# Combinations of x spread over five breaks of VectorE, and the first two blocks' weights split during attention

## What was changed

Five things are changed. The combinations of x for the next pair (`make_t1`, `make_t2`, `make_t4`) are cut at other places and start one block earlier, in all five blocks of a pair, and two of the remainders (`rest_t`) stand ahead of the first corner sums of a block. ScalarE rounds T1 one block earlier. The weights `a` and `b` of quads 0 and 1 are loaded from the 10th and 12th unit of attention on, and summed, rounded and split during attention; for that the two output-weight blocks of `first_w` lie in the `WO` parts of both weight slots, which adds one piece to the first split. The output weights of quads 0, 1 and 2 are loaded and rounded later than before. In the second layer the last piece of `w2` is rounded in step 2 and no longer in step 3.

```diff
--- before.py
+++ after.py
@@ -205,9 +205,12 @@
             if start < SLOT:
                 assert start + n <= SLOT
                 return w[:, T_ODD, half, start:start + n]
-            return w[:, W_ODD, half, S4 + start - SLOT:S4 + start - SLOT + n]
-
-        FIRST_CUTS = (0, PW, 2 * PW, 3 * PW, 4 * PW, SLOT, PPG1 * PW)
+            slot, at = (W_EVEN, W_ODD)[(start - SLOT) // D], WO + (start - SLOT) % D
+            assert at + n <= SLOT
+            return w[:, slot, half, at:at + n]
+
+        FIRST_CUTS = (0, PW, 2 * PW, 3 * PW, 4 * PW, SLOT, SLOT + D, PPG1 * PW)
+        FIRSTS = len(FIRST_CUTS) - 1
 
         def w_slot(n):
             return (W_EVEN, W_ODD)[n % 2]
@@ -250,11 +253,11 @@
             return tensor[:, slot2(fp), half, i * PW:(i + 1) * PW]
 
 
-        LEAD_SPLIT = {2: (0, 1), 3: (2, 3), 4: (4, 5)}
+        LEAD_SPLIT = {2: (0, 1), 3: (2, 3), 4: (4, 5, 6)}
         X2_AT = {2 * BPP: 0, 2 * BPP + 1: 1, 2 * BPP + 2: 2, 2 * BPP + 3: 3}
 
         def order_of_sums(n):
-            return {0: 0, 1: 2, 2: 1}.get(n, n - 1 if n % 2 == 0 else n + 1 if n + 1 < QUADS else n)
+            return {0: 0, 1: 1, 2: 2}.get(n, n - 1 if n % 2 == 0 else n + 1 if n + 1 < QUADS else n)
 
         def hidden(step):
             return ps[:, 2 * (step % 2):2 * (step % 2) + 2, 0:TILE]
@@ -340,9 +343,10 @@
             for unit in range(2 * RING, UNITS):
                 load_v(unit - RING)
                 load_qk(unit)
-            load_ab(0)
-            load_wo(0)
-            load_ab(1)
+                if unit == 10:
+                    load_ab(0)
+                if unit == 12:
+                    load_ab(1)
             sp.dma_start(coef[:, 0:4], a.partition_broadcast(P)).then_inc(coef_loaded, 16)
             sp.dma_start(coef[:, 4:6], b.partition_broadcast(P)).then_inc(coef_loaded, 16)
             for unit in range(UNITS - RING, UNITS):
@@ -350,7 +354,6 @@
 
             sp.wait_ge(av_done, UNITS)
             load_ab(2)
-            load_wo(2)
             for blk in range(BLOCKS):
                 if blk > 0:
                     sp.wait_ge(p3_done, 2 * blk)
@@ -358,6 +361,7 @@
                     sp.wait_ge(sum_done1, DC * 2 * blk)
                 else:
                     sp.wait_ge(out_done, G1)
+                    load_wo(0)
                 load_wo(2 * blk + 1)
                 if 2 * blk + 4 < QUADS:
                     sp.wait_ge(ws_ready, 3 * (2 * blk + 3))
@@ -365,6 +369,9 @@
                 if 0 < blk < BLOCKS - 1:
                     sp.wait_ge(wo_ready, 2 * blk + 1)
                     load_wo(2 * blk + 2)
+                if blk == 0:
+                    sp.wait_ge(wo_hi_done, 1)
+                    load_wo(2)
                 if blk == 2 * BPP:
                     sp.wait_ge(p3_done, 2 * QPP)
                     for i in range(PPF2):
@@ -406,8 +413,6 @@
             def sums(n):
 
                 pool.wait_ge(ab_loaded[n % 2], 32 * (n // 2 + 1))
-                if n == 1:
-                    pool.wait_ge(out_done, G1)
                 half = lambda at: raw_w(n, at, at + HALF)
                 nc.gpsimd.tensor_tensor(half(S1), half(S3), half(A22), ALU.add).then_inc(s1_done, 1)
                 pool.wait_ge(s1_done, order_of_sums(n) + 1)
@@ -462,24 +467,25 @@
                 pool.wait_ge(t_hi_done, T_OPS * pair + T_ORDER.index(i) + 1)
                 nc.gpsimd.tensor_tensor(lo, raw, hi, ALU.subtract).then_inc(t_ready, 1)
 
-            for i in range(PPG1):
+            for i in range(FIRSTS):
                 rest_first(i)
             make_t1(0)
             make_t2(0)
             make_t4(0)
             sums(0)
+            sums(1)
             for i in T_ORDER:
                 rest_t(0, i)
             rest_ws(0)
-            rest_wo(0)
+            rest_ws(1)
             sums(2)
             for blk in range(BLOCKS):
-                sums(2 * blk + 1)
-                rest_ws(2 * blk + 1)
+                if blk > 0:
+                    sums(2 * blk + 1)
+                    rest_ws(2 * blk + 1)
                 if blk < BLOCKS - 1:
                     rest_ws(2 * blk + 2)
-                if blk > 0:
-                    rest_wo(2 * blk)
+                rest_wo(2 * blk)
                 rest_wo(2 * blk + 1)
                 if 2 * blk + 4 < QUADS:
                     sums(2 * blk + 4)
@@ -699,7 +705,7 @@
                                          for c in range(DC)])
                     last.then_inc(ab_done, 1)
                 else:
-                    pe.wait_ge(w_ready, PPG1)
+                    pe.wait_ge(w_ready, FIRSTS)
                     pe.wait_ge(g_ready, G1 * t + G1)
                     for c in range(DC):
                         if last and c == 2:
@@ -807,7 +813,7 @@
                 def split_first():
                     for n in LEAD_SPLIT.get(i, ()):
                         at, to = FIRST_CUTS[n], FIRST_CUTS[n + 1]
-                        act.wait_ge(raw1_loaded[n], 16)
+                        act.wait_ge(raw1_loaded[min(n, PPG1 - 1)], 16)
                         nc.scalar.copy(first_w(HI, at, to - at), y_flat[:, at:to]).then_inc(w_hi_done, 1)
 
                 def copy_qk():
@@ -858,9 +864,9 @@
 
             def round_wo(n):
                 act.wait_ge(wo_loaded[n % 2], 16 * (n // 2 + 1))
-                if n == 1:
+                if n < 2:
                     act.wait_ge(out_done, G1)
-                elif n >= 2:
+                else:
                     act.wait_ge(sum_done1, DC * 2 * (n // 2))
                 nc.scalar.copy(w[:, w_slot(n), HI, WO:SLOT], raw_w(n, WO, SLOT)).then_inc(wo_hi_done, 1)
 
@@ -871,7 +877,7 @@
 
             def round_t(pair, i):
                 raw, hi, lo = t_parts(pair, i)
-                act.wait_ge(t_made, T_MAKES * pair + (T_MAKES if i == T4 else 6))
+                act.wait_ge(t_made, T_MAKES * pair + {T1: 3, T2: 6, T3: 6, T4: T_MAKES}[i])
                 nc.scalar.copy(hi, raw).then_inc(t_hi_done, 1)
 
             nc.scalar.preload_act_table_set("natural_log_exp_and_others")
@@ -898,18 +904,21 @@
                 for r in range(2 * RING):
                     attention(2 * j + (LEAD + r) // RING, (LEAD + r) % RING, {0, 1, 2, 3})
                     merged_block(2 * j + r // UPT, r % UPT)
-                    if j == 1 and r == 4:
+                    if j == 1 and r == 3:
                         round_t(0, T1)
                         round_t(0, T2)
-                    if j == 1 and r == 5:
+                    if j == 1 and r == 4:
                         round_t(0, T3)
                         round_t(0, T4)
+                    if j == 1 and r == 5:
+                        round_w(0, 0)
+                        round_w(0, 1)
             for r, stages in enumerate(({0, 1, 2, 3}, {1, 2, 3}, {2, 3})):
                 attention((TAIL + r) // RING, (TAIL + r) % RING, stages)
                 merged_block(MERGED - 1, r, True)
-                round_w(0, r)
-                if r == 2:
-                    round_wo(0)
+                if r == 0:
+                    round_w(0, 2)
+                round_w(1, r)
 
             def step1(kk):
                 act.wait_ge(ab_done, kk + 1)
@@ -963,16 +972,19 @@
                     round_g(n - 1, 1)
                 copy_p7(n)
                 copy_u2(n)
-                round_w(n + 1, 0)
+                if blk > 0:
+                    round_w(n + 1, 0)
                 pair, part = blk // BPP + 1, blk % BPP
+                if pair < PAIRS and part == 2:
+                    round_t(pair, T1)
                 if pair < PAIRS and part == 3:
-                    round_t(pair, T1)
                     round_t(pair, T2)
                     round_t(pair, T3)
                 if pair < PAIRS and part == 4:
                     round_t(pair, T4)
-                round_w(n + 1, 1)
-                round_w(n + 1, 2)
+                if blk > 0:
+                    round_w(n + 1, 1)
+                    round_w(n + 1, 2)
                 if blk in X2_AT:
                     round_x2(X2_AT[blk])
                 if blk > 2 * BPP:
@@ -983,8 +995,7 @@
                         round_w(n + 2, i)
                 round_g(n, 1)
                 seed(n + 1)
-                if blk > 0:
-                    round_wo(n)
+                round_wo(n)
                 copy_p7(n + 1)
                 copy_u2(n + 1)
                 round_wo(n + 1)
@@ -1045,8 +1056,9 @@
                 if m // SPG2 + 1 < GROUPS2 and m % SPG2 >= 4:
                     i = m % SPG2 - 4
                     round_w2(2 * (m // SPG2 + 1) + i // PPF2, i % PPF2)
+                if m == 2:
+                    round_w2(1, PPF2 - 1)
                 if m == 3:
-                    round_w2(1, PPF2 - 1)
                     round_x2(TILES - 2)
                 if m == 5:
                     round_x2(TILES - 1)
@@ -1157,7 +1169,7 @@
                 nc.vector.tensor_tensor(x_lo[:, :, tok], y[:, t, :].rearrange("p (c n) -> p c n", c=DC),
```

(20 more changed lines are left out.)

## The computation

```python
# chunked attention: 4 batches, 8 heads, 576 tokens in chunks of 64, head size 64
scores = scale * q_c @ k_c.T ; attn = softmax(scores) ; out = attn @ v_c
x = out as (2304 tokens, 512)
x = ((x @ w_a) * (x @ w_b)) @ w_out          # d_ff 1536
h = x @ w_in                                 # d_ff 2048
g = (a0 + a1*h + a2*h*h + a3*h*h*h) / (1 + |b0|*|h| + |b1|*h*h + 1e-6)
return g @ moe2_w_out
```

## Baseline

| | before |
|---|---|
| time, median of 3 runs | 927.95 us (927.69 to 928.31) |
| span of the profiled execution | 926.1 us |
| TensorE busy, matmul | 903.2 us (98%) |
| VectorE busy | 676.3 us (73%) |
| ScalarE busy | 515.5 us (56%) |
| GpSimd busy | 361.4 us (39%) |
| chain that ended last | PE 90%, DVE 5%, issue 2%, ACT 1%, POOL 1% |

### One profiled run, no edit

The page is one execution under the profiler, slowest core; times in us unless marked ns, Lnnn a source line. Parts: engine busy times, 40 slices in busy tenths (PEclk is TensorE's granted clock), DMA queues, the critical chain, the costliest instruction groups (busy, mean ns, idle before and its releaser), DMA issues.

```text
span 926.1 us, 14075 instructions
## 1 busy us (share of the span) xinstructions
PE 903.2 (98%) x5596; PEld 852.7 (92%) x5596; DVE 676.3 (73%) x874; ACT 515.5 (56%) x786; POOL 361.4 (39%) x301
## 2 busy tenths in 40 slices
PE   8999999899899999999999989999999999999998
PEld 8899999899899999999999989999999999999996
DVE  3656552467655666665664798998999999989987
ACT  4655564333444445445553577776766666665662
POOL 2106133777867777778985223210111001100000
PEclk9999999999999999999999999999999999999999
DMA  9754611122122222123212020002000100000102
GB/s 212 165 104 103 137 24 35 58 69 65 49 69 69 69 69 58 51 73 106 84 53 73 20 91 1 1 1 91 0 1 1 57 35 1 1 1 22 48 35 102
DMA packets 103234, 53.35 MB, mean 58 GB/s; under 512 B 58880, under 2 KB 94720, under 8 KB 103168
## 3 DMA queue, kind: packets, MB, share of 16 engines
q1 hardware_dynamic: 103168, 52.45, 21.3%
HBM read 47.71 MB, written 4.72 MB: 57 GB/s over the span
## 4 chain that ended last, share of the span: by engine, by line
PE 90%; DVE 5%; issue 2%; ACT 1%; POOL 1%; DVEq 0%; ACTq 0%; POOLq 0%
PE ps L590 41%; PE ps L758 21%; PE ps L637 20%; PE ps L509 3%; PE ps L533 2%; PE ps L551 2%; PE ps L505 1%; DVE g_lo L1150 1%; POOL w L424 0%; PE ps L626 0%; DVE w L1168 0%; DVE w L1189 0%; DVE tmp L1138 0%; ACT g_hi L946 0%; DVE tmp L1247 0%
## 5 line engine op out<-in xcount | busy, mean ns | idle before, releaser
L590 PE MATMUL ps<-x_hi,w 128*128 128x384 f32 x960 | 255.3, 337 | 0.2 <-issue 0.2
L758 PE MATMUL ps<-w,g_hi 128*128 128x512 f32 x576 | 177.6, 391 | 2.6 <-POOL w L434 2.6
L590 PEld LDWEIGHTS ps<-x_hi,w 128*128 128x128 f32 x960 | 174.4, 188 | 2.9 <-issue 0.5
L590 PE MATMUL ps<-x_lo,w 128*128 128x384 f32 x480 | 160.8, 335 | 0.0
L590 PE MATMUL ps<-g_hi,w 128*128 128x384 f32 x560 | 148.7, 336 | 0.7 <-issue 0.7
L637 PE MATMUL ps<-x_hi,w 128*128 128x384 f32 x480 | 137.1, 341 | 11.8 <-DVE tmp L1138 8.1
L434 POOL TENSOR_TENSOR w<-w 128x512 fp32r<-128x512 f32 x32 | 46.9, 1470 | 240.5 <-ACT w L870 240.5
L758 PEld LDWEIGHTS ps<-w,g_hi 128*128 128x128 f32 x576 | 107.3, 188 | 23.9 <-POOL w L434 2.9
L758 PE MATMUL ps<-w,g_lo 128*128 128x512 f32 x288 | 112.1, 392 | 0.0
L1128 DVE TENSOR_TENSOR y<-y,ps 128x384 f32<-128x384 f32 x120 | 65.7, 553 | 59.5 <-PE ps L590 59.5
L637 PE MATMUL ps<-w 128*128 128x384 f32 x540 | 103.3, 334 | 0.0
(11 more groups left out here) (113 smaller groups left out, 1593.8 us busy)
## 6 DMA issues: line engine op xcount, KB each, us to landing
w<-in_moe_w_out SPq DMA_DIRECT2D x32, 256.0 KB, 3.5
out<-y SPq DMA_DIRECT2D x18, 256.0 KB, 2.0
y<-in_q SPq DMA_DIRECT2D x16, 256.0 KB, 4.3
y<-in_k SPq DMA_DIRECT2D x16, 256.0 KB, 4.5
y<-in_v SPq DMA_DIRECT2D x16, 256.0 KB, 3.3
w<-in_moe_w_a SPq DMA_DIRECT2D x16, 256.0 KB, 3.0
w<-in_moe_w_b SPq DMA_DIRECT2D x16, 256.0 KB, 3.4
w<-in_moe_w_in SPq DMA_DIRECT2D x16, 256.0 KB, 3.9
```

The costliest lines, as they stand in the source:

```text
L590: last = nc.tensor.matmul(dst, left, right, start=n == 0, stop=n == 3 * len(pairs) - 1)
L758: last = nc.tensor.matmul(out_bank(n), left[:, 2 * (m % 2) + e, u * P:(u + 1) * P], w[:, slot2(fp), right, DC * HALF + e * D:DC * HALF + ( ...
```

## A guess before measuring

The prediction took TensorE to bound the kernel, busy for 903.2 of 926.1 us. Gains of 7.7 + 2.9 + 2.6 less 0.2 us made 13.0 us, giving 915.0 us, range 913.4 to 918.5.

## Measured

Run time went down by 1.7%.

| | before | after |
|---|---|---|
| time, median of 4 runs each | 927.82 us (927.50 to 928.31) | 912.51 us (911.71 to 912.73) |
| ratio after / before | | 0.9833, 95% interval 0.9816 to 0.9850 |
| span of the profiled execution | 926.1 us | 909.9 us |
| TensorE busy (matmul) | 903.2 us | 898.4 us |
| TensorE idle (span less busy) | 22.9 us | 11.5 us |

The change saves 15.3 us in the median. The two profiled executions differ by 16.2 us: 11.4 us are less idle time of TensorE, and 4.8 us are less busy time, with the same 5596 matmuls. That second part is not in the list of waits at all.

The account below looks back on a forecast made before the run.

Parts of the forecast that it names:

- pricing a wait by its length: TensorE's six waits for VectorE's corner sum, 8.1 us in all: 7.7 us expected back.
- The edges of the corner sums: VectorE's third break, 1.93 + 2.05 us, might cost 0.1 us; first corner sum slips 0.2 us, mostly inside TensorE's margin.
- The size of the combinations: VectorE's five breaks per pair: filled with about 1, 2.9, 3.9, 2.9 and 3.4 us of combinations.
- The wait for the seed: Block 1's weights: of the 3.7 us wait, about 0.8 us returns waiting for ScalarE's seed; gain 2.9 us.
- The last piece of the second layer: Last piece of second-stage weights, rounded one step earlier: the 2.6 us wait goes.
- The work moved into attention: A copy more in the lead and more ScalarE and GpSimd work in attention, where both idle: costs 0.2 us.
- strongest counter-case: Weight loads queued ahead of q, k, v hold attention up twice, 16 us in all: 931 us; slower 0.02.

## Looking back

### Why the forecast of 915.0 us, 913.4 to 918.5, was wrong

The kernel became faster, as forecast, but the time of 912.51 us lies under the range: 15.3 us were gained where 13.0 were forecast.

**Main cause of the outcome.** TensorE sets the end, and the change took eight waits of 14.4 us off it while it brought 3.0 us of new ones; idle time fell from 22.9 to 11.5 us in the profiled executions. On top, its 5596 matmuls took 4.8 us less: before, the clock had fallen to 1.2 GHz for about 3.4 us behind each of two waits (1.7 us lost each time, 3.4 us in all), and each wait costs 0.28 us more than its row (waits of 0.97 us cost 1.25 us). With one wait of 6.14 us put into the changed kernel, the clock fell to 0.50 and the wait cost 9.0 us. By the starts of the same matmuls in the traces of before and after, the first block brought 2.3 us, the six places where TensorE waited for a corner sum (the sum of VectorE with which a quad begins) 11.3 us, and the wait in the second layer 2.3 us.

**The step that failed: pricing a wait by its length.** The forecast said that of 8.1 us of waits for the corner sum 7.7 us come back, and put what goes with a wait, the refill and the clock, at nothing. That term alone was 3.6 us too small, more than the 2.5 us by which the forecast missed. With the combinations of x spread alone, the kernel was 10.3 us faster in the median, and the same matmuls came 11.3 us earlier behind the places of the six waits of 8.1 us: 8.1 + 6 x 0.28 = 9.8 us, and 1.5 us for the stretch at 1.2 GHz behind the longest. The rows to see it were in the trace of before: windows with a granted clock of 0.50 and 7 matmuls in 2 us. The page of the profile before showed it too, faintly, as a mean of 341 ns for the quads' matmuls with x_hi (334 ns after).

**The edges of the corner sums: no loss seen.** The forecast allowed 0.1 us for the break of VectorE with 3.9 us of combinations and a 0.2 us slip of the first corner sums. The changed kernel has no wait at either place from 180 us on.

**The size of the combinations: wrong.** The forecast gave the first of the five breaks about 1 us; it holds two combinations, not one, 2.9 us by the trace of before. In the first block they took 4.5 us, since GpSimd works beside them, and TensorE waited 1.46 us, a wait that the forecast did not have; it hid part of the miss, as it made the kernel slower. With most of GpSimd's work there left out or moved behind them, the two took 1.9 us and the kernel 910.56 us, 2.0 us less than the changed kernel's 912.51.

**The wait for the seed: right in kind, too small in size.** The forecast was that behind the weights a wait of 0.8 us would appear for the seed, ScalarE's first copy into the bank, because ScalarE rounds three pieces first. It was 1.23 us. With two of the three moved behind the seed it was gone and the kernel took 911.32 us. The net for this part was put at 2.9 us. Alone it brought 4.2 us in the median (4.0 us by the starts of the same matmuls), because a stretch at 1.2 GHz went with the wait; beside the combinations, with their own wait of 1.46 us, about 2.3 us of it were left by the start of block 1.

**The last piece of the second layer: right, with a small return.** It was put at 2.6 us. With this part alone the kernel took 924.53 us, 3.5 us less, of which about 1 us can't be laid to it. By the starts of the same matmuls it brings 2.8 us and 0.5 us comes back some 30 us later, where TensorE meets slow steps of VectorE beside GpSimd's remainders of x. One such step (L1247 before, 2.88 us where its mean is 1.11) was as slow before, and was presumably hidden there by the 2.6 us that TensorE was late; no run tries it.

**The work moved into attention: a small cost, as forecast.** The forecast charged 0.2 us for more work in attention and named as its strongest counter-case that the loads hold attention up, to 931 us. The merged part of attention has no new wait. At its end, near 142 us, TensorE is idle for 0.99 us and not for 0.73 us, and the same two numbers stand in every trace with these weights moved and in every one without: a cost of about 0.3 us.

What stays open: in which executions a wait of 2.4 to 2.6 us draws a stretch at 1.2 GHz. The profiled run of before had it behind the 2.4 us wait and not behind the 2.6 us one, the kernel with the combinations alone had it behind the 2.6 us one, the kernel with the first blocks' weights alone behind both, and the kernel with the last piece alone didn't have it behind the 2.4 us one. Behind the 3.7 us wait all three traces that have that wait show it, and behind waits of 1.84 us or less none does. So a forecast can only have a chance for it, with 1.7 us (half of the 3.4 us lost in two such stretches) for each one that comes.

### What to carry to other kernels

Where TensorE sets the end, price a wait as its row, plus the refill (0.28 us here), plus a share of the clock: look at the granted clock in narrow windows behind every long wait (here those of 2.4 us and more) before you sum. And when two parts of a change fill the same block, forecast that block with both in: here the weights alone gave 4.2 us and the combinations 10.3 us, but in the first block they met and made a wait that neither brought alone. An instruction of VectorE that reads two tensors in SBUF took twice as long and more beside GpSimd as alone here; take the duration that holds where the change puts it.

### What the runs showed of the hardware

**A wait's cost beyond its length.** Waits of 0.97 us cost 1.25 us each (four of them, the same to 0.02 us); the one of 1.84 us, without a fall of the clock, 2.12 us; the one of 2.37 us, with one, 4.2 us; the one of 6.14 us, 9.0 us.

**VectorE beside GpSimd.** The same instruction on 128x768 float32, reading x_hi and x_lo, took 0.95 us beside an idle GpSimd and 2.03, 2.04 and 2.59 us in the first block where GpSimd was already at work; `w <- x_lo, x_hi` took 0.96 us and 1.92 to 2.49 us. The Trainium skill, page "SBUF — State Buffer", section "SBUF: two separate sides", says that VectorE and GpSimd share one pair of ports that is given out as a lock for a whole instruction, and that a VectorE operation with two inputs in SBUF needs it against a GpSimd operation that reads SBUF. These numbers agree. In the later breaks the first combination takes 0.94 us and the next ones 1.93 to 2.05 us, with GpSimd at work there too; by the numbers of the first block about half of that is not their own work, but only the first block was tried.

**The first microseconds differ between executions.** The first 22 matmuls took 4.95 us in the trace of before, 4.68 us in that of after and 4.10 us with the last piece of the second layer alone, with the same instructions there. What differs is when TensorE's pace doubles: from 6 or 7 matmuls in 1 us to 12 between 7 and 8 us before, at 7 us after, and between 5 and 6 us in the third. What follows can shift by it, so a difference under 1 us between two single executions need not come from the change.
